# Routing the two token tiles of a pair together in a fused attention and mixture-of-experts kernel

### Which function is being tuned?

```python
# attention, per block of the sequence, state kept per head
intra = ((qb @ kb.T) * Dmask) @ vb
inter = (qb * lam_pow) @ kv_state
kv_state = lam_block * kv_state + (kb * rev_pow).T @ vb
# mixture of experts: B=2, S=768, D=512, E=8, F=1024
for b in range(B):
    prev_e = -1
    for s in range(S):
        fresh_e = int(np.argmax(logits[b, s]))
        if s == 0 or local_gate[b, s] < 0.5:
            e = fresh_e
        else:
            e = prev_e if prev_e >= 0 else fresh_e
        prev_e = e
        h = np.maximum(x[b, s] @ w1[e], 0.0)
        out[b, s] = p[e] * (h @ w2[e])
# second block
gate = sigmoid(causal_conv(x, conv_w))     # 5 taps
return (gate * (x @ w_val)) @ w_out
```

### Which lines change?

`choose`, `transpose_pick`, `run_experts`, `route` and `place` take a pair `p` instead of a tile `t`. The two batches lie side by side on partitions (0 and 32 for the picks, 64 and 96 for the fresh or held columns), so that one transpose, one scan over experts, one scan over ranks and one route product serve both. The two batches share slots, so a small column, `other_count`, carries the count of the other batch into the rank. The hold columns are made from ones in PSUM as before, and slot casts are made one column at a time. The initial warming products of TensorE go from 14 to 24. The scatters are regrouped, and one half of a weight split moves from GpSimd to VectorE in expert 0.

```diff
@@ GpSimd
-                pool.wait_ge(slot_ok, min(t + 1, TILES - LATE) if t < TILES - LATE else TILES)
+                pool.wait_ge(slot_ok, t // B * B + B if t < TILES - LATE else TILES)
...
-                half = t - SPLIT_FROM - 1
-                if t == 4:
-                    scatter(0)
                 if t >= 4:
+                    scatter(t - 4)
+                if t == TILES - 2:
                     scatter(t - 3)
-                if t == TILES - 2:
                     low_late(TILES - 4)
                     low_late(TILES - 3)
-                if half >= 0:
+                half = {6: 0, 8: 1, 9: 2, 10: 3}.get(t)
+                if half is not None:
                     split_lo_half(half // 2, half % 2)
@@ VectorE, new functions
+            def choose(p):
+                t = B * p
+                dve.wait_ge(logit_ok, t + B)
+                for b in range(B):
+                    nc.vector.max(top_v[:, b, :], logit[:, t + b, 0:E])
+                nc.vector.tensor_scalar(fresh[:, 0:1], logit[:, t, E:E + 1], fresh_below[:, 0:1], None, ALU.is_lt)
+                link(nc.vector.tensor_scalar(fresh[:, 1:2], logit[:, t + 1, E:E + 1], fresh_below[:, 0:1], None, ALU.is_lt))
...
+                nc.vector.max_index(top_i[:, 0, :], top_v[:, 0, :], logit[:, t, 0:E])
+                link(nc.vector.max_index(top_i[:, 1, :], top_v[:, 1, :], logit[:, t + 1, 0:E]))
+                nc.vector.tensor_copy(top_f[:, 0:1], top_i[:, 0, 0:1])
+                link(nc.vector.tensor_copy(top_f[:, 1:2], top_i[:, 1, 0:1]))
+                if p:
+                    dve.wait_ge(pickT_ok, p)
+                for b in range(B):
+                    nc.vector.tensor_scalar(pick[:, b, 0:E], iota8_ps, top_f[:, b:b + 1], fresh[:, b:b + 1],
+                                            ALU.is_equal, ALU.mult)
+                for b in range(B):
+                    last = nc.vector.tensor_scalar(pick[:, B + b, 0:E], ones8_ps, fresh[:, b:b + 1], None, ALU.is_gt)
+                last.then_inc(pick_ok, 1)
+
+            def run_experts(p):
+                q = p % 2
+                dve.wait_ge(pickT_ok, p + 1)
+                if p >= 2:
+                    dve.wait_ge(route_ok, p - 1)
+                link(nc.vector.tensor_copy(hold[:, :], ps_pick[2 * Q:ROWS, 0:P]))
+                link(nc.vector.tensor_tensor_scan(member[:, q, :], hold[:, :], ps_pick[0:BOTH, 0:P],
+                                                  member_f[:, 1 - q, P - 1:P] if p else 0.0, ALU.mult, ALU.add))
+                link(nc.vector.tensor_tensor_scan(rank[:, q, :], ones_ps, member_f[:, q, :],
+                                                  rank[:, 1 - q, P - 1:P] if p else 0.0, ALU.mult, ALU.add))
+                link(nc.vector.tensor_copy(other_count[Q:BOTH, q:q + 1], rank[0:E, q, P - 1:P]))
+                nc.vector.scalar_tensor_tensor(rank_own[:, q, :], rank[:, q, :], other_count[:, q:q + 1], member_f[:, q, :],
+                                               ALU.add, ALU.mult).then_inc(rank_ok, 1)
+                link(nc.vector.tensor_copy(other_count[0:E, 1 - q:2 - q], rank[Q:BOTH, q, P - 1:P]))
+
+            def place(p):
+                dve.wait_ge(route_ok, p + 1)
+                tiles = slice(B * p, B * p + B)
+                link(nc.vector.tensor_scalar(far[:, tiles], ps_routed(p)[:, :, E + 1], float(CAP), FAR, ALU.is_gt, ALU.mult))
+                nc.vector.tensor_copy(route_tok[:, tiles, :], ps_routed(p))
+                link(nc.vector.tensor_tensor(slot_f[:, tiles], ps_routed(p)[:, :, E], far[:, tiles], ALU.add))
+                for t in range(B * p, B * p + B):
+                    last = nc.vector.tensor_copy(slot_u[:, t:t + 1], slot_f[:, t:t + 1])
+                last.then_inc(slot_ok, B)
@@ VectorE, order
-                if 3 <= t < TILES - LATE + 3:
-                    place(t - 3)
-                if t >= 1:
-                    choose(t - 1)
-                if t >= 2:
-                    run_experts(t - 2)
+                if t % B == 0 and t >= 2 * B:
+                    place(t // B - 2)
+                if t % B == 0 and t >= B:
+                    choose(t // B - 1)
+                if t % B == 1 and t > B:
+                    run_experts(t // B - 1)
             hot_slots(TILES - 4)
+            hot_slots(TILES - 3)
             sum_logits(TILES - 1)
-            choose(TILES - 1)
-            run_experts(TILES - 2)
-            hot_slots(TILES - 3)
-            run_experts(TILES - 1)
+            choose(TILES // B - 1)
+            run_experts(TILES // B - 1)
             hot_slots(TILES - 2)
             hot_slots(TILES - 1)
@@ VectorE, expert 0
                 if not begun:
+                    unit(e, 2, 0)
                     unit(e, 2, 1)
@@ TensorE
-            warm(14, ps_route)
+            warm(24, ps_route)
...
+                if t % B == 0 and t >= 2 * B:
+                    route(t // B - 2)
+                if t % B == 1 and t > B:
+                    transpose_pick(t // B - 1)
                 if t >= B:
                     between(t)
                 if t < KEPT:
                     keys_values(t)
-                if t >= 3:
-                    route(t - 3)
-                if t >= 2:
-                    transpose_pick(t - 2)
                 within(t)
```

More of the change, by code:

```diff
@@ L39 @@
 Q = 32
+ROWS = 3 * Q + E
+BOTH = Q + E
 LATE = 4
@@ L71, in moe_kernel @@
         over_step = sb("over_step", [P, OVER, E])
-        route_rhs = sb("route_rhs", [Q + E, E + 2], F32R)
+        route_rhs = sb("route_rhs", [ROWS, B, E + 2], F32R)
+        fold = sb("fold", [BOTH, E])
         iota_col = sb("iota_col", [E, 1])
@@ L89, in moe_kernel @@
         top_i = sb("top_i", [P, 2, 8], U32)
-        top_f = sb("top_f", [P, 2, 1])
+        top_f = sb("top_f", [P, 2])
         logit = sb("logit", [P, TILES, E + 1])
         top_l = sb("top_l", [P, TILES])
-        fresh = sb("fresh", [P, 2, 1])
-        pick = sb("pick", [P, 2, Q + E])
+        fresh = sb("fresh", [P, 2])
+        pick = sb("pick", [P, 4, Q])
         prob_e = sb("prob_e", [P, TILES, E])
         prob_sum = sb("prob_sum", [P, TILES])
-        hold = sb("hold", [E, 2, P])
-        member_rank = sb("member_rank", [Q + E, 2, P], F32R)
-        member = member_rank[0:E]
+        hold = sb("hold", [BOTH, P])
+        member_rank = sb("member_rank", [ROWS, 2, P], F32R)
+        member = member_rank[0:BOTH]
         member_f = member.bitcast(F32)
-        rank_own = member_rank[Q:Q + E]
+        rank_own = member_rank[2 * Q:ROWS]
+        other_count = sb("other_count", [BOTH, 2])
         route_tok = sb("route_tok", [P, TILES, E + 2])
@@ L105, in moe_kernel @@
         sigmoid_of_one = sb("sigmoid_of_one", [P, 1])
-        far = sb("far", [P, 2, 1])
-        late_far = sb("late_far", [P, 2, 2])
+        far = sb("far", [P, TILES])
         slot_f = sb("slot_f", [P, TILES])
@@ L113, in moe_kernel @@
         p_den = sb("p_den", [P, TILES])
-        counts_d = sb("counts_d", [E, E])
+        counts_d = sb("counts_d", [BOTH, E])
         counts = sb("counts", [P, E])
@@ L171, in moe_kernel, with ps_routed @@
         ones8_ps = ps_kv[:, PAIRS * D + E:PAIRS * D + 2 * E]
-        ones_ps = ps_pick[0:E, P:2 * P]
-        rank = ps_pick[0:E, 2 * P:4 * P].rearrange("p (q n) -> p q n", q=2)
+        ones_ps = ps_pick[0:BOTH, P:2 * P]
+        rank = ps_pick[0:BOTH, 2 * P:4 * P].rearrange("p (q n) -> p q n", q=2)
         def ps_h(sems, e, g):
             return bank[g % 2 + (6 if sems is first and isinstance(e, int) and e == 0 else 0)]
-        def ps_late_route(t):
-            at = (t - TILES + LATE) // 2 * (E + 2)
-            return (ps_xT if t % 2 else ps_route)[:, at:at + E + 2]
+        def ps_routed(p):
+            routed = ps_xT if p == TILES // 2 - 1 else ps_route
+            return routed[:, 0:B * (E + 2)].rearrange("p (t n) -> p t n", t=B)
         ps_count = ps_xT[:, 4 * Q:4 * Q + E]
@@ L884, in _ @@
             nc.vector.memset(pick[:, :, :], 0.0)
+            nc.vector.memset(fold[:, :], 0.0)
+            nc.vector.memset(other_count[:, :], 0.0)
             nc.vector.memset(member_rank[:, :, :].bitcast(F32), 0.0)
-            nc.vector.memset(route_rhs[:, :].bitcast(F32), 0.0)
+            nc.vector.memset(route_rhs[:, :, :].bitcast(F32), 0.0)
             link(nc.vector.memset(no_add[:, :], 0.0))
@@ L902, in _ @@
             nc.vector.memset(fresh_below[0:1, :], ALWAYS_FRESH)
-            nc.vector.tensor_copy(route_rhs[0:E, 0:E], ident[0:E, 0:E])
-            nc.vector.tensor_copy(route_rhs[0:E, E:E + 1], iota_col[:, :])
-            nc.vector.memset(route_rhs[Q:Q + E, E:E + 2].bitcast(F32), 1.0)
+            for b in range(B):
+                own = slice(b * Q, b * Q + E)
+                nc.vector.tensor_copy(route_rhs[own, b, 0:E], ident[own, own])
+                nc.vector.tensor_copy(route_rhs[own, b, E:E + 1], iota_col[:, :])
+                nc.vector.memset(route_rhs[2 * Q + b * Q:2 * Q + b * Q + E, b, E:E + 2].bitcast(F32), 1.0)
```

(67 more changed lines are left out.)

14 lines of the change are left out of this document (removed).

### What did one profiled run look like?

The page is one execution under the profiler, slowest core; times in us unless marked ns, Lnnn a source line. Parts: engine busy times, 40 slices in busy tenths (PEclk is TensorE's granted clock), DMA queues, the critical chain, the costliest instruction groups (busy, mean ns, idle before and its releaser), DMA issues.

```text
span 345.0 us, 6786 instructions
## 1 busy us (share of the span) xinstructions
PE 337.2 (98%) x2558; PEld 304.9 (88%) x2558; DVE 236.2 (68%) x513; ACT 177.2 (51%) x300; POOL 68.9 (20%) x66
## 2 busy tenths in 40 slices
PE   8999999979999999999999999999999999999996
PEld 7888888869989889899899898998999898889986
DVE  5779999986974826818629357277183799999910
ACT  2334555514734635628346357274473887577422
POOL 3634899944000000000000000000220650000000
DMA  7999999343894593693764936937321450100112
GB/s 192 417 410 405 403 404 399 139 170 124 279 339 175 161 345 121 262 330 124 252 234 125 349 138 235 345 113 259 108 63 48 139 155 30 61 32 30 65 61 91
DMA packets 31148, 70.15 MB, mean 203 GB/s; under 512 B 2704, under 2 KB 3216, under 8 KB 30608
## 3 DMA queue, kind: packets, MB, share of 16 engines
q1 hardware_dynamic: 26192, 59.25, 47.4%
q0 software_dynamic: 1920, 6.29, 5.5%
q10 hardware_dynamic: 3008, 4.22, 3.3%
HBM read 55.08 MB, written 14.68 MB: 202 GB/s over the span
## 4 chain that ended last, share of the span: by engine, by line
PE 85%; DVE 8%; ACT 2%; DMA 2%; issue 2%; POOL 0%; SPq 0%; DVEq 0%; ACTq 0%; POOLq 0%
PE bank L1274 81%; DMA qkv_sb<-qkv 2%; DVE w_raw L1205 2%; PE bank L1431 2%; ACT w_raw L771 1%; DVE scores_sb L914 1%; DVE w_sp L1169 1%; DVE bank L961 1%; DVE member_rank L959 1%; ACT w_raw L773 1%; PE bank L1344 1%; DVE w_raw L1220 0%; DVE hold L958 0%; PE bank L1477 0%; DVE x_all L1177 0%
## 5 line engine op out<-in xcount | busy, mean ns | idle before, releaser
L1274 PE MATMUL bank<-w_sp,h_sp 128*128 128x512 f32 (+1 forms) x480 | 106.8, 381 | 0.1
L1274 PEld LDWEIGHTS bank<-w_sp,h_sp 128*128 128x128 f32 x480 | 86.4, 188 | 16.8 <-DVE w_raw L1220 0.3
L1274 PE MATMUL bank<-x_sp,w_sp 128*128 128x256 f32 x768 | 93.6, 283 | 0.0
L1274 PEld LDWEIGHTS bank<-x_sp,w_sp 128*128 128x128 f32 x768 | 93.1, 192 | 0.5
L1004 DVE TENSOR_TENSOR w_sp<-w_raw,w_sp 128x1024 fp32r<-128x1024 f32 x63 | 74.4, 1221 | 11.8 <-ACT w_sp L631 11.5
L631 ACT ACTIVATE w_sp<-w_raw 128x1024 fp32r<-128x1024 f32 x68 | 68.5, 1056 | 13.6 <-PE bank L1274 13.6
L1084 DVE SCALAR_TENSOR_TENSOR h_sp<-bank,h_sp 128x512 fp32r<-128x512 f32 x32 | 22.0, 689 | 57.4 <-ACT h_sp L670 57.4
L670 ACT ACTIVATE h_sp<-bank 128x512 fp32r<-128x512 f32 x32 | 19.1, 598 | 46.5 <-PE bank L1274 46.5
L574 POOL DMA_INDIRECT x_all<-y_slots,early_u x3 | 3.8, 1277 | 165.2 <-DMA y_slots<-y_out 164.6
L1274 PE MATMUL bank<-w_sp 128*128 128x384 f32 x192 | 35.5, 338 | 0.5 <-ACT w_sp L757 0.5
L1274 PEld LDWEIGHTS bank<-w_sp 128*128 128x128 f32 x192 | 33.5, 188 | 2.0 <-DVE w_sp L1169 0.8
(11 more groups left out here) (147 smaller groups left out, 381.5 us busy)
## 6 DMA issues: line engine op xcount, KB each, us to landing
w_raw<-w SPq DMA_DIRECT2D x32, 1024.0 KB, 5.7
qkv_sb<-qkv SPq DMA_DIRECT2D x22, 512.0 KB, 12.4
x_slots<-zeros SPq DMA_DIRECT2D x4, 1024.0 KB, 15.0
x_in<-x_slots SPq DMA_DIRECT2D x7, 512.0 KB, 6.8
y_slots<-y_out ACTq DMA_DIRECT2D x7, 512.0 KB, 5.5
out<-x_in SPq DMA_DIRECT2D x11, 256.0 KB, 2.0
w_raw<-w_val SPq DMA_DIRECT2D x1, 1024.0 KB, 5.2
w_raw<-w_out SPq DMA_DIRECT2D x1, 1024.0 KB, 6.3
```

The source lines that it names most:

```text
L1274: return nc.tensor.matmul(o, lhsT, rhs, start=start, stop=stop, skip_group_check=free)
```

### How long did it take before?

| what | value |
|---|---|
| time, median of 3 runs | 346.78 us |
| span of the profiled execution | 345.0 us |
| TensorE busy | 337.2 us, 98% |
| VectorE busy | 236.2 us, 68% |
| ScalarE busy | 177.2 us, 51% |
| GpSimd busy | 68.9 us, 20% |
| from 40 to 50 us: TensorE, VectorE, GpSimd busy | 10.00, 9.07, 8.76 us |
| from 70 to 80 us: the same | 8.16, 8.16, 4.19 us |

### What happened to the run time?

About level: a run takes 0.23% more time than it did.

The changed kernel takes 348.06 us, the median of 12 runs (346.60 to 348.71), against 347.11 us (346.75 to 348.31, 12 runs) before. The ratio is 1.0023, with a 95% interval of 1.0013 to 1.0034: slower by 0.23%, where 344.9 us was forecast. The profiled execution took 348.24 us with a span of 346.4 us, against a span of 345.0 before.

A forecast was written before the change was run, and what follows sets the result against it. TensorE was taken to bound the kernel to about 56 us, then VectorE to the end of the first stage. Terms 1.3 - 1.5 - 1.9 + 0.2 = -1.9 us gave 344.9 us, range 342.8 to 347.3 us.

The forecast's parts named there:

- 1.3 us lost at the start: First scores: twenty more warming records start them some 2 to 3 us late, part hidden, 1.3 us counted as lost.
- 1.5 us given back to TensorE: Token tiles: one transpose (0.22 us) and one route product fewer per pair, over about four pairs, some 1.5 us gained.
- 1.9 us by VectorE's shorter routing: End of first stage: 4.8 us a pair instead of 6.7, so the last two tiles' masks start about 1.9 us earlier.
- The very last routing gains nothing: Last routing: two tiles in one pass, but waiting behind two slot masks ahead of the last logits, 0.2 us lost.
- The other stages move with it: Stages after the first: they shift along with the summed change of -1.9 us.
- The way to the other side: Warming records at slow pace, 4.2 us, and transfers denying TensorE's 1.5 us: about 348.0 us; slower by over 0.2% had 0.16.

### Why was the prediction wrong?

**The mechanism up to the last tile was right.** The prediction summed 1.3 us lost at the start, 1.5 us given back to TensorE by fewer transposes and route products, and 1.9 us by VectorE's shorter routing, 2.1 us in all. VectorE's last mask of the scores began 2.70 us earlier (62.43 against 65.13 us), the last products with the router 1.98 us earlier (66.39 against 68.37 us). The single terms were less exact. Scores of the first tile began 0.84 us later (8.27 against 7.43 us), not 2 to 3 us: the twenty more records of the ten more warming products took 1.3 us together. The pace doubled on the way, eight records from 1.5 to 3 us and sixteen from 4.5 to 6 us; the profile gives the granted clock as 1.00 in both stretches, so it does not name the cause. And the transfers took a part of TensorE's gain: it waited 2.2 us in total for tile data, against 0.4 us before.

**The step that failed** is the one on the end of the stage: "The very last routing gains nothing", counted as 0.2 us lost, and then "The other stages move with it". It asked only what VectorE's order of work costs, took for granted that everything else would be ready 1.9 us earlier too, and had no term for TensorE's clock. At the end of the stage 1.9 of the 1.98 us were lost, not 0.2, and the clock cost 1.57 us more. Two inputs did not come earlier.

- *The slot rows of expert 0*, its input, which GpSimd scatters to DRAM and TensorE's next stage reads back. Pair routing places tiles 6 and 7 together, so their scatters leave GpSimd back to back, behind a weight split of 2.37 us and the scaling of tile 11. The rows were asked for at 67.88 us (67.30 before), and TensorE waited 3.02 us for them.
- *The slot masks*, with which products place the last four tiles. The last tile's logits now stand behind two masks, and these fell on GpSimd's last weight split. One took 2.70 us instead of 0.35, so that the last logits were summed at 70.65 us (70.05 before), although the router's products were done 2 us sooner.

With these the last 16 products of the late rows (expert 0's input from the last four tiles) began at 75.93 us against 76.02: of the 1.98 us, 0.09 were left. With GpSimd's last weight half given to VectorE the masks took 0.66 us and the time did not fall (348.32 us); in the profiled run the rows landed late and the clock fell too. With both halves given away and the clock kept up, rows and masks came sooner, the last 16 products began at 74.38 us, 1.64 us before their time in the kernel before, and the kernel took 346.23 us. The same fillings (but a longer first one) with the halves left on GpSimd gave 347.47 us, so the two halves are worth 1.24 us at full clock. That shows where the gain was lost; how much the rows and how much the masks took is not told apart.

**The main cause of the slower time is TensorE's clock.** A lost gain alone would leave the time where it was; the changed kernel is slower because all its runs lost clock in the gaps between TensorE's products, where only some runs of the kernel before do. It was busy 6.1 of the 10 us from 65 to 75 us, against 8.4 before; then the granted clock was 0.66, and the last 16 products took 3.65 us instead of 2.08. That is 1.57 us, and with the 0.09 left the products of this stage ended 1.48 us later than before (79.51 against 78.03 us). The spans differ by 1.4 us (346.4 and 345.0). The kernel before pays the same price in some runs only: 67 of 154 were below full clock, at medians of 348.25 to 348.5 us, and two of the twelve it was compared with if their times tell it (348.15 and 348.31 us). The changed one was below full clock in all twelve, at a median of 348.06. So at a fallen clock the two kernels are alike, and the 0.95 us between the medians is mostly the number of runs that fell. (Two runs of the changed kernel took 346.60 and 346.95 us at a mean clock of 0.995; what they did otherwise is not known.) With all idle stretches filled with products on zeros all runs of both were at full clock, at 347.47 and 347.07 us, and the group of slower runs had gone. The page "TensorE: Matmul & The Clock Gate" of the Trainium skill, section "HAM oscillation — how this bites in real kernels", describes the pattern: waits for transfers between groups of products bring the clock down, and the next group starts at half speed. The trace agrees, with the addition that the fall did not hang on the one long wait: with the 3 us wait alone filled, eight of twelve runs still had the fall, and in the profiled one TensorE's longest wait in this stretch was 1.0 us.

**The way to the other side that I named was another one.** I priced a slow pace of the warming records and transfers that eat TensorE's 1.5 us, for 348.0 us. The measured time is close to that figure, but not for that reason: the records cost 1.3 us and not 4.2. Whether the ten products cost something of their own is not settled. In the kernel before they cost 0.6 us at full clock, while the changed kernel with 14 and filled gaps took 348.02 us against 347.47 with 24. The changed kernel with 14 and no other edit took 353.5 us, 3.4 us of it a stall that ended at 275 us and for which the trace names nothing; it went when the ten products were put elsewhere. In the kernel before, six warming products fewer did not bring it about. That it hangs on where TensorE's instructions lie was argued only.

What stays open besides: the 0.4 us between the two filled kernels at full clock was not explained; in the profiled runs 0.33 us of it stand at the end of the tile stage (78.70 and 78.37 us).

### What carries over to other kernels?

Where a change makes the engine on the path faster, follow each input of the next stage back to its own issue: here the rows of the next stage came through another engine's queue, and they, not the work that was cut, set when it could begin. Look at which GpSimd operations run in the stretch into which VectorE's work will move. And where TensorE waits in several short gaps, compare runs by their granted clock before their medians: products on zeros in every gap took the changed kernel from 348.06 to 347.47 us, and the one with both halves moved from 347.04 to 346.23. Fillings fit one pattern of gaps: after later edits had moved the waits, up to eight of twelve runs fell again.

### What did the runs show of the hardware that was not expected?

- A TensorE clock fall of a few microseconds is enough to split runs of the same kernel into two groups: 87 and 67 of 154 runs, 1.4 to 1.5 us apart. Full clock in all twelve runs was had only with the gaps filled, and not in every filled kernel. The fall needed no long gap: it came in a run whose longest TensorE wait there was 0.9 us (clock 0.66 from 75 to 80 us, the kernel before with 24 warming products).
- A VectorE mask of 128x256 took 2.70 us beside a GpSimd subtraction and 0.35 us beside its twin, which ran after it.
- With ten products fewer at the very start and no other edit, the profiled run had a stall of 3.4 us that ended at 275 us; with the clock fall behind it (0.69) it cost some 4.3 us. With the ten moved to another place there was none.
- Where a 1 MB load of weights was issued within 0.2 us of the last scatter (81.51 and 81.35 us), the rows that wait for the scatters could be asked for 6.5 us after it; where the load came 2 us after it (82.54 and 80.56 us), 2.9 us. That the load is the cause is argued.
